# Attention scores on three PSUM banks, with the middle bank shared, and products on two banks

**Trace summary.** The page is one execution under the profiler, slowest core; times in us unless marked ns, Lnnn a source line. Parts: engine busy times, 40 slices in busy tenths (PEclk is TensorE's granted clock), DMA queues, the critical chain, the costliest instruction groups (busy, mean ns, idle before and its releaser), DMA issues.

```text
span 1043.4 us, 21859 instructions
## 1 busy us (share of the span) xinstructions
PE 976.9 (94%) x8662; PEld 876.9 (84%) x8662; DVE 706.7 (68%) x1628; ACT 445.9 (43%) x1038; POOL 224.7 (22%) x349
## 2 busy tenths in 40 slices
PE   5658999999998899999999998999999999999998
PEld 2126888888877899999999997999999999788887
DVE  7955777787776897896965857877878778521210
ACT  6845878877884211111225752223242234222210
POOL 0003565655559121111010031111211110000000
PEclk9877999999999999999999999999999999999999
DMA  8851174637123013023052311412213117534220
GB/s 289 249 185 36 48 256 128 189 89 216 37 69 104 1 46 107 21 78 96 24 178 82 103 41 44 129 50 84 89 53 123 46 47 252 188 105 151 91 98 33
DMA packets 78404, 110.94 MB, mean 106 GB/s; under 512 B 7392, under 2 KB 48992, under 8 KB 78304
## 3 DMA queue, kind: packets, MB, share of 16 engines
q1 hardware_dynamic: 78304, 109.56, 32.4%
HBM read 67.97 MB, written 41.56 MB: 105 GB/s over the span
## 4 chain that ended last, share of the span: by engine, by line
PE 83%; DVE 8%; issue 1%; POOL 1%; ACT 0%; DVEq 0%; POOLq 0%
PE bank L1456 43%; PE bank L1492 15%; PE at_score L585 10%; PE bank L1475 7%; PE at_out L600 6%; DVE at_prob L460 4%; PE at_turn_lower L552 2%; DVE t_lo L771 1%; DVE at_prob_rem L460 1%; DVE u_r L1210 1%; PE at_turn_upper L552 0%; POOL at_prob L433 0%; PE at_turn_r L552 0%; POOL t_sums L746 0%; POOL t_sums L751 0%
## 5 line engine op out<-in xcount | busy, mean ns | idle before, releaser
L1456 PE MATMUL bank<-t_hi,u_hi 128*128 128x288 f32 x1176 | 348.5, 296 | 13.1 <-DVE t_lo L771 5.6
L1456 PE MATMUL bank<-t_hi,u_lo 128*128 128x288 f32 x1176 | 348.9, 297 | 0.0
L1456 PE MATMUL bank<-t_lo,u_hi 128*128 128x288 f32 x1176 | 348.6, 296 | 0.0
L1456 PEld LDWEIGHTS bank<-t_hi,u_hi 128*128 128x128 f32 x1176 | 223.0, 190 | 14.9 <-DVE t_lo L771 6.3
L1456 PEld LDWEIGHTS bank<-t_lo,u_hi 128*128 128x128 f32 x1176 | 223.0, 190 | 0.0
L1456 PEld LDWEIGHTS bank<-t_hi,u_lo 128*128 128x128 f32 x1176 | 223.0, 190 | 0.0
L1323 ACT COPY u_p<-bank 128x288 f32<-128x288 f32 x84 | 33.1, 395 | 275.9 <-PE bank L1456 275.9
L460 DVE CUSTOM_DVE_ANT_0 at_prob<-at_score,ai_bias 128x576 f32<-128x576 f32 x128 | 91.9, 755 | 48.7 <-PE at_score L585 48.6
L585 PE MATMUL at_score<-ai_qkv 64*128 64x288 f32 x640 | 105.6, 450 | 19.2 <-DVE at_low L460 13.2
L433 POOL TENSOR_SCALAR at_prob<-at_prob,at_rinv 128x576 f32<-128x576 f32 x128 | 93.8, 745 | 77.5 <-DVE at_rinv L470 77.5
L600 PE MATMUL at_out<-at_pt,ai_qkv 128*64 128x128 f32 (+1 forms) x1600 | 98.1, 269 | 0.8 <-ACT at_xo L521 0.5
(11 more groups left out here) (100 smaller groups left out, 1659.6 us busy)
## 6 DMA issues: line engine op xcount, KB each, us to landing
ai_qkv<-in_qkv SPq DMA_DIRECT2D x16, 928.0 KB, 7.7
scratch_g<-u_r SPq DMA_DIRECT2D x24, 576.0 KB, 2.9
g_raw<-scratch_g SPq DMA_DIRECT2D x9, 1536.0 KB, 6.9
scratch_bias<-bias_out SPq DMA_DIRECT2D x36, 295.5 KB, 3.5
scratch_h<-u_r SPq DMA_DIRECT2D x12, 576.0 KB, 2.9
h_raw<-scratch_h SPq DMA_DIRECT2D x8, 864.0 KB, 4.9
ai_bias<-scratch_bias SPq DMA_DIRECT2D x16, 288.0 KB, 2.8
u_raw<-in_moe_w SPq DMA_DIRECT2D x36, 128.0 KB, 3.0
```

The costliest lines, as they stand in the source:

```text
L1456: last = nc.tensor.matmul(to, w[:, weight, kt], t[c][:, act, kt], start=(kt == 0 and s == 0), stop=(kt == 1 and s == 2))
```

**Starting point.**

| what | value |
|---|---|
| median of 3 runs | 1045.88 us (1042.36 to 1046.5) |
| profiled execution, its own time | 1045.59 us |
| its span | 1043.4 us |
| TensorE matmul busy (PE) | 976.9 us (94%) |
| VectorE busy (DVE) | 706.7 us (68%) |
| ScalarE busy (ACT) | 445.9 us (43%) |
| GpSimd busy (POOL) | 224.7 us (22%) |
| score matmuls, first and last start | 67.1 and 309.4 us |
| PE busy from 100 to 150 and from 250 to 300 us | 49.67 and 47.43 us of 50 |
| mean granted TensorE clock, 100 to 300 us | 1.00 of full speed |

**Task.**

```python
scores = scale * np.matmul(q, k.transpose(0, 1, 3, 2))
...
scores = scores + bias.transpose(2, 0, 1)[None, :, :, :]
scores = scores - np.max(scores, axis=-1, keepdims=True)
attn = np.exp(scores)
attn = attn / (np.sum(attn, axis=-1, keepdims=True) + 1e-09)
return np.matmul(attn, v).astype(np.float32)
```

**Patch.** The two heads' score buffers were two banks each, with 288 columns in each bank. Now three banks hold both: head 0 takes columns 0 to 575 of the 1536, head 1 the columns 960 to 1535. So head 0 has 512 columns in the first bank and 64 in the middle one, head 1 has 64 columns in the middle bank and 512 in the third. The matmuls are cut in the same way, and a new semaphore orders the two writes to the middle bank. VectorE waits once for both heads. The bank that is free takes a second product buffer; the products take the two in turn. The first user of each bank in the layers waits for what was last in it.

```diff
-        score = [ps(f"score{a}", [P, 2, 512]) for a in range(2)]
+        score_all = ps("score", [P, 3 * 512])
+        outp = [ps("out0", [P, 512])]
         turn = [ps(f"turn{n}", [P, 512]) for n in ("_lower", "_upper")]
         turn_r = ps("turn_r", [P, 512])
-        outp = ps("out", [P, 512])
+        outp.append(ps("out1", [P, 512]))
+
+    score = [score_all[:, 0:S], score_all[:, 3 * 512 - S:3 * 512]]
...
             if a == 0:
                 dve.wait_ge(bias_loaded[i], 48 * (u // B + 1))
-            dve.wait_ge(scored, 2 * s + a + 1)
+                dve.wait_ge(scored, 2 * s + 2)
...
-                out=probs(s, a)[own].rearrange("p (c j) -> p c j", c=2),
-                in0=score[a][own, :, 0:HALF],
-                in1=bias[own, n].rearrange("p (c j) -> p c j", c=2),
+                out=probs(s, a)[own], in0=score[a][own], in1=bias[own, n],
...
-            nc.scalar.copy(xo[u % XO][:, to:to + n], outp[:, 0:n]).then_inc(out_done, 1)
+            nc.scalar.copy(xo[u % XO][:, to:to + n], outp[s % 2][:, 0:n]).then_inc(out_done, 1)
...
             wait(pe, biased, 2 * s)
-            for half in range(2):
-                cols = slice(HALF * half, HALF * half + HALF)
-                for a in range(2):
-                    rows = slice(D * a, D * a + D)
-                    queries = q_rem[e][rows] if i == 0 else q[e][rows, P * (i - 1):P * i]
-                    last = nc.tensor.matmul(score[a][:, half, 0:HALF], queries, k[e][rows, cols], start=True, stop=True)
-                    if half:
-                        last.then_inc(scored, 1)
+            rows = [slice(D * a, D * a + D) for a in range(2)]
+            queries = [q_rem[e][own] if i == 0 else q[e][own, P * (i - 1):P * i] for own in rows]
+
+            def part(a, c0, c1):
+                return nc.tensor.matmul(score[a][:, c0:c1], queries[a], k[e][rows[a], c0:c1], start=True, stop=True)
+
+            part(0, FULL * P, S).then_inc(scored_rem, 1)
+            part(1, REM, S)
+            part(0, 0, FULL * P).then_inc(scored, 1)
+            pe.wait_ge(scored_rem, s + 1)
+            part(1, 0, REM).then_inc(scored, 1)
...
-            wait(pe, out_done, s)
+            wait(pe, out_done, s - 1)
...
-        if k < 4:
+        if k < 3:
             self.bias_read(pe)
-        elif k < 6:
+        elif k in (4, 5):
             pe.wait_ge((self.taken_lower, self.taken_upper)[k - 4], self.steps)
...
-            pe.wait_ge(self.out_done, self.steps)
+            pe.wait_ge(self.out_done, self.steps - (1 if (self.steps - 1) % 2 else 0) if k == 3 else self.steps)
```

More of the change, by code:

```diff
@@ L327, in attention @@
     FULL, REM, TILES = given.FULL, given.REM, given.TILES
-    HALF = S // 2
     UNITS = B * H // 2
@@ L347, in attention @@
         ps = Space(nc, ctx, "at_").ps
-        score = [ps(f"score{a}", [P, 2, 512]) for a in range(2)]
+        score_all = ps("score", [P, 3 * 512])
+        outp = [ps("out0", [P, 512])]
         turn = [ps(f"turn{n}", [P, 512]) for n in ("_lower", "_upper")]
         turn_r = ps("turn_r", [P, 512])
-        outp = ps("out", [P, 512])
+        outp.append(ps("out1", [P, 512]))
+    score = [score_all[:, 0:S], score_all[:, 3 * 512 - S:3 * 512]]
     padded = sem("padded")
+    scored_rem = sem("scored_rem")
     turned = sem("turned")
@@ L599, in product @@
                     keys = FULL if n == FULL else n + a * STEPS
-                    last = nc.tensor.matmul(outp[D * a:D * a + D, 0:own.stop - own.start],
+                    last = nc.tensor.matmul(outp[s % 2][D * a:D * a + D, 0:own.stop - own.start],
                                             v[e][:, 2 * FULL + a if n == FULL else FULL * a + n],
```

**Effect.** The edit cost 1.2% of the run time.

The kernel after takes 1057.13 us (median of 4 runs, 1055.79 to 1059.62) beside 1046.18 us for the kernel before. The recorded ratio is 1.0123, with a 95% interval of 1.0099 to 1.0147. The quotient of these two medians is 1.0105, which lies inside it. So the change costs about 11 to 13 us.

What follows compares the result with a forecast made beforehand. The prediction took the attention loop through VectorE, going from 2.98 to about 3.3 us, as the limit everywhere. With some slack it counted 0.25 us a step over 80 steps, 20 us, giving 1066 us, range 1052 to 1078.

Steps and rivals of the forecast that it cites:

- Two limits: Attention stage, 80 steps: the loop through VectorE and TensorE's own work lie close together, each 2.98 us a step.
- the loop through VectorE: Attention: a step's scores wait until VectorE has read both heads of the step before; 2.98 us, forecast about 3.3.
- TensorE's own work: Attention, scores to scores on full tiles with VectorE hardly in the chain: 2.98 us, forecast to rise to 3.11.
- 0.13 us more for the new cut: Score matmuls on TensorE: about three turns of 512 columns and one of 64 take 1.30 us, 0.13 more.
- five turns: Score matmuls: 1.17 us of records read as five turns with both heads overlapping, an estimated 0.234 us per 288 columns.
- head 0's early end: Attention: VectorE could start on head 0 one turn (0.23 us) before head 1's end; the change loses this.
- some slack: Attention loop: with some slack, 0.25 us a step was taken, over 80 steps 20 us.
- The strongest way to the other side: Attention: long and short parts hide each other, scores 1.0 us, 0.1 us a step, about 1037 us; chance of faster 0.08.
- The second product bank gives nothing back: Attention products: the second bank removes a wait of only 0.8 us in total, so it gives nothing back.

**Why the prediction was right in its direction and too large in its size.**

The main cause of the 1.23% is the cut of each head's 576 score columns into 512 and 64. With that cut alone, each head still on two banks of its own, the kernel took 1052.95 us beside 1044.30 (ratio 1.0079), and VectorE began to read 1.49 us after the first score matmul instead of 1.38. The second cause is that VectorE waits for both heads: with that alone the kernel took 1047.57 us (ratio 1.0033). Each step became about 0.14 us longer, where 0.25 was forecast.

- *Two limits lie close together in attention, the loop through VectorE and TensorE's own work, 2.98 us each.* Right. After the change the loop takes about 3.12 us and TensorE's own cycle about 3.08, and 10.9 of the 12.4 us of span lie between the first and the last score matmul.
- *TensorE needs 0.13 us more for the new cut.* The size was near, by luck: in the kernel with the cut alone the score records last 1.35 us instead of 1.24 and VectorE starts 0.11 us later. The reading behind it, five turns in which the heads overlap, each a fifth of 1.17 us, was wrong. The 1.17 us is only what the chain of waits counts of the records, which span 1.24. The score records of the kernel before come in pairs that start together, so the heads run side by side and there are four turns. Over four such turns each head still makes two passes over all its 576 columns, however they are cut, so by turns alone the cut would have cost nothing. (A matmul here has two records, and so has its weight load; each matmul record is called a pass.) These are the lines of one of its steps in TensorE's timeline:

```profile
168.38 0.51 PE L585 MATMUL at_score<-ai_qkv 64*128 64x288 f32 x2
168.72 0.41 PE L585 MATMUL at_score<-ai_qkv 64*128 64x288 f32 x2
168.97 0.41 PE L585 MATMUL at_score<-ai_qkv 64*128 64x288 f32 x2
169.21 0.41 PE L585 MATMUL at_score<-ai_qkv 64*128 64x288 f32 x2
```

  What costs is the weight load. Two loads for one head follow each other after 0.11 us, and a pass over 64 columns, by estimate 0.053 us, is over before the next load is. With 416 and 160 columns, where every pass outlasts a load, VectorE started after 1.38 us again and the kernel took 1044.49 us beside 1045.59 (ratio 0.9997, 0.9985 to 1.0009) with like parts one after the other, and 1045.96 us (the same ratio) in the order of the change. With 512 and 64 columns, putting the long parts of both heads ahead of the short ones took the ratio from 1.0079 to 1.0039: one load of the chain stood open instead of two.
- *VectorE starts 0.23 us later because it loses head 0's early end.* This is the step that failed. It followed from the five turns; with four, both heads' last matmuls start together, and there was next to no head start to lose. With the wait for both heads alone VectorE started 0.04 us later (1.423 us instead of 1.381, medians over the steps), not 0.23. What is left of the head start lies between the two heads' semaphore updates: they are 42 or 43 ns apart in the trace, although the matmul records that make them end 7 ns apart, and VectorE starts 0.13 us after the one that it waits for. The Trainium skill, "TensorE: Matmul & The Clock Gate", Part 3, section "The cost: per-tile semaphore tail", says that increments at the end of concurrent matmuls are made one after the other, about 26 ns each; the trace agrees that they come one after the other, and has 42 to 43 ns between the two.
- *So the loop goes to about 3.3 us and is the limit everywhere, 20 us in all.* Two parts of 0.13 and 0.23 us became 0.11 and 0.04. VectorE's first read moved by 0.15 us in the kernel after, the mean step by 0.14 us, and 80 steps made 10.9 us. TensorE's own cycle rose by 0.10 us, from 2.97 to 3.07 or 3.08, so the loop did not become the limit everywhere: from the 21st step on, 23 of 59 steps did not wait for VectorE. The forecast took 0.25 us a step, for "some slack", and not the 0.3 and more by which its own loop grew. That brought it nearer to the measured time, though no row was given for the slack.
- *The strongest way to the other side: long and short parts hide each other and the scores shrink to 1.0 us.* They did not: the score records grew from 1.24 to 1.35 us.
- *The second product bank gives nothing back.* Right: with all products in one bank again the kernel took 1057.15 us, beside 1057.13.

**What to carry to other kernels.**

Before a matmul is cut unevenly, compare its shortest part with the weight load that comes behind it: here a load took 0.11 us, so a 64-column part of 0.053 us left each such load half open, while parts of 160 and 416 columns cost no more than two of 288. Count overlap in the records before building on it: if two operands' matmuls start in pairs, there is next to no early half to lose, here 0.04 us. A freed buffer is worth the wait that it removes, and that wait can be read beforehand; here it was 0.8 us in a thousand.

**What the runs showed of the hardware that was not expected.**

Matmuls of two heads on different rows of the array ran side by side throughout, and each head's next weight load went on behind its own running matmul: before, four passes come 0.24 us apart from the second on, which is the 0.240 us of 288 columns (0.83 ns each), with nothing added for a load of 0.11 us. The Trainium skill, "TensorE: Matmul & The Clock Gate", Part 3, section "The mechanism", says in its list of what overlaps that a weight load overlaps with running matmuls only where their row groups differ. These records disagree: by estimate, loads in series with their own head's passes would set them 0.35 us apart (0.11 and 0.24). They fit what the same section says before that, that a load may also go ahead when it is for the background weight buffer. The same page's section "LDWEIGHTS (loading the stationary operand)" gives a load's time as its columns over 1.2, in ns, whatever the rows; the estimate for 128 columns is 107 ns, and the 0.11 us between loads here, with 64 rows, agrees.

The semaphore updates of the two heads' last matmuls did not come earlier where the matmul that was issued last is recorded as ending first. In a step of the kernel with the cut alone, the records of head 0's long part and of head 1's short part end 1.346 and 1.298 us after the first score record, and the two updates come after 1.360 and 1.402 us: neither before head 0's record had ended, and 42 ns apart as ever. This fits updates in the order of issue. The ends are modelled by the profiler, so the updates are the surer sign.
